# Attention, SoLU layer and expert layer in one kernel: PSUM banks of the packed values and the rank, order of VectorE's work, and place of some low parts

**Profiler page.** How to read it: one execution, slowest core, us unless ns; L and a number is a source line. 1 busy time by engine, 2 the same in 40 slices (tenths; PEclk the granted TensorE clock), 3 DMA queues, 4 the chain that set the end, 5 groups by cost and what they waited for, 6 DMA issues and landing times.

```text
span 940.2 us, 19772 instructions
## 1 busy us (share of the span) xinstructions
PE 892.0 (95%) x6476; PEld 821.7 (87%) x6477; DVE 561.0 (60%) x1405; ACT 418.4 (45%) x897; POOL 478.7 (51%) x737
## 2 busy tenths in 40 slices
PE   5979899999999999998989989999999999999998
PEld 3658788888888888888878989999999999999995
DVE  2665767776777767789895463364555554333731
ACT  3644455665555555565544122253433444222521
POOL 4241345445445534577776364455555656554552
PEclk9979999999999999999999989999999999999999
DMA  8602655555656543376543171153444435111111
GB/s 347 205 11 68 180 168 171 169 172 154 190 173 200 172 136 113 123 236 193 174 148 108 49 240 41 45 156 115 137 134 140 140 103 175 52 37 39 42 49 38
DMA packets 91026, 125.56 MB, mean 134 GB/s; under 512 B 47888, under 2 KB 68560, under 8 KB 90960
## 3 DMA queue, kind: packets, MB, share of 16 engines
q1 hardware_dynamic: 79216, 95.52, 32.7%
q0 software_dynamic: 11744, 29.22, 10.2%
HBM read 87.85 MB, written 36.85 MB: 133 GB/s over the span
## 4 chain that ended last, share of the span: by engine, by line
PE 56%; issue 21%; POOL 15%; DVE 4%; ACT 2%; DMA 1%; SPq 0%; POOLq 0%; ACTq 0%; DVEq 0%
PE ps L1926 21%; PE ps L1949 19%; PE ps L1876 6%; POOL zr L619 6%; POOL y_sorted L644 3%; PE ps L1838 2%; POOL small L608 1%; PE ps L1965 1%; PE ps L1809 1%; PE ps L1847 1%; POOL small L602 1%; PE ps L1747 1%; PE ps L1681 1%; DVE key L1257 1%; DMA kb<-k_t 1%
## 5 line engine op out<-in xcount | busy, mean ns | idle before, releaser
L1876 PE MATMUL ps<-w_out,zr 128*128 128x264 f32 (+1 forms) x1728 | 234.1, 289 | 0.4 <-ACT zr L876 0.4
L1876 PEld LDWEIGHTS ps<-w_out,zr 128*128 128x128 f32 x1728 | 218.7, 190 | 15.4 <-issue 11.4
L1926 PE MATMUL ps<-xr,W 128*128 128x288 f32 x1536 | 212.3, 300 | 4.6 <-DVE hT L1429 2.9
L1926 PEld LDWEIGHTS ps<-xr,W 128*128 128x128 f32 x1536 | 209.5, 192 | 5.1 <-DVE hT L1429 3.1
L1949 PE MATMUL ps<-hT,W 128*128 128x288 f32 x1440 | 194.6, 295 | 0.3 <-DVE hT L1429 0.3
L1949 PEld LDWEIGHTS ps<-hT,W 128*128 128x128 f32 x1440 | 192.8, 188 | 0.5 <-DVE hT L1429 0.5
L679 POOL DMA_INDIRECT out<-yb,idx_s x135 | 139.6, 1034 | 35.6 <-issue 31.3
L619 POOL TENSOR_TENSOR zr<-z_in,zr 128x1024 fp32r<-128x1024 f32 x34 | 80.9, 2379 | 109.0 <-ACT zr L876 109.0
L1429 DVE SCALAR_TENSOR_TENSOR hT<-ps,hT 128x288 fp32r<-128x288 f32 x128 | 57.0, 455 | 120.8 <-ACT hT L995 120.8
L1002 ACT ACTIVATE yb<-yt,gate_s 128x128 f32<-128x128 f32 x135 | 41.2, 389 | 156.7 <-DVE yt L1436 156.7
L589 POOL TENSOR_TENSOR small<-half 128x1 f32<-128x1 f32 x63 | 19.4, 309 | 144.6 <-ACT yb L1002 134.9
(11 more groups left out here) (250 smaller groups left out, 1344.4 us busy)
## 6 DMA issues: line engine op xcount, KB each, us to landing
raw_x<-w_exp SPq DMA_DIRECT2D x40, 512.0 KB, 5.0
z_blocks<-zt SPq DMA_DIRECT2D x34, 512.0 KB, 2.8
z_in<-z_blocks SPq DMA_DIRECT2D x136, 128.0 KB
vb<-v_t SPq DMA_DIRECT2D x16, 640.0 KB, 5.8
x_raw<-y_sorted POOLq DMA_DIRECT2D x64, 146.2 KB, 3.3
kb<-k_t SPq DMA_DIRECT2D x16, 576.0 KB, 4.6
qb<-q_t SPq DMA_DIRECT2D x144, 64.0 KB, 3.0
raw_e<-w_exp SPq DMA_DIRECT2D x8, 512.0 KB, 4.3
```

What stands on the lines that cost most here:

```text
L1876: mm = nc.tensor.matmul(ps[:, 4 + c, 0:cols], zr[:, a, k * P:(k + 1) * P], w_out[:, b, k, c, 0:cols], start=(n == 0), stop=(n == 3 * KF - 1))
L1926: mm = nc.tensor.matmul(ps[:, c % UB, 0:TW], W[:, a, k * F + c * P:k * F + (c + 1) * P], xr[:, b, k, :], start=(a + b + k == 0), stop=(b = ...
```

**Old kernel.**

| what | value |
|---|---|
| time, median of 3 runs | 944.6 us (941.87 to 944.83) |
| the profiled execution's own time, its span | 941.77 us, 940.2 us |
| TensorE busy | 892.0 us (95%) |
| VectorE busy | 561.0 us (60%) |
| GpSimd busy | 478.7 us (51%) |
| ScalarE busy | 418.4 us (45%) |
| chain that ended last | TensorE 56%, issue 21%, GpSimd 15%, VectorE 4% |

**Computes.**

```python
# B, H, S, DH = 8, 8, 576, 64; 32 packed rows per head; N = 4608 tokens, D = 512, F = 1024, E = 8
p_packed = sm_attn(p, k, v)                  # softmax attention of the 32 packed rows
x = sm_attn(q, p_packed, p_packed)           # -> [N, D]
h = x @ w_in
solu = h * softmax(h)
y = (layer_norm(solu) * g_ln) @ w_out        # [N, D]
logits = y @ w_gate
expert_idx = argmax(logits)                  # one expert per token
gate_w = softmax(logits)[expert_idx]
out = gate_w * (relu(y @ w1[expert_idx]) @ w2[expert_idx])
```

**Modification.** The packed values and their turned form leave the upper half of bank 6, which the scores use, for the bank that held the unit's turned exponentials (all units of that stretch but its first; the four before it stay where they were). The rank moves from bank 7, which the turned probabilities use, to bank 6. VectorE picks at the start of a turn and reads the rank behind `a_lo`. The low part of a turned tile (`z_lo`) is formed by VectorE in turns with no unit to pack or fold, and by GpSimd in the others. `first_hi` and `first_lo` come earlier in their turns, and at the border the hidden low parts of expert tiles 0 and 1 stand in a new order among the tables, the turns of rows and the scaling.

```diff
--- before.py
+++ after.py
@@ -251,7 +251,7 @@
         s_ps = ps[:, 6, 0:2 * P]
         a_ps = ps[:, 7, 0:2 * P]
         b_ps = ps[:, 5, :]
-        g_ps = ps[:, 7, :]
+        g_ps = ps[:, 6, :]
 
 
         constants_set, zeroed, small_weights_in, numbers_set, numbers_cast, blanks_set = map(
@@ -342,6 +342,10 @@
 
             return 1 if t == 2 else t - 2 if t > 3 else None
 
+        def z_on_pool(t):
+
+            return there(t) and (unit_at(t) is not None or m_at(t) is not None)
+
         def y_tile(t):
 
             return t - 2 if t > 2 else None
@@ -397,10 +401,10 @@
             return ps[:, k_bank(u), ET0:ET0 + P]
 
         def unit_packed(u):
-            return ps[:, k_bank(u) + 1, 0:P] if u < HP else ps[:, 6, 2 * P:3 * P]
+            return ps[:, 6, 2 * P:3 * P] if u == HP else ps[:, k_bank(u) + 1, 0:P]
 
         def unit_turned(u):
-            return ps[:, k_bank(u) + 1, P:2 * P] if u < HP else ps[:, 6, 3 * P:4 * P]
+            return ps[:, 6, 3 * P:4 * P] if u == HP else ps[:, k_bank(u) + 1, P:2 * P]
 
         def m_rows(u, part, s, cols):
 
@@ -713,9 +717,15 @@
             factor(0)
             for t in range(2, NT):
                 r = row_tile(t)
-                if t > 3:
+                if t > 3 and z_on_pool(t):
                     z_lo(t - 2)
+                if t == NT - 1:
+
+                    po.wait_ge(first_lo_done, NCH)
+                    nc.gpsimd.memset(small[:, 63:64], 0.0).then_inc(expert_lo_done, NCH)
                 factor(t - 1)
+                if 0 <= t - LAST < NCH:
+                    first_lo(t - LAST)
                 if (t + 1) % TPP == MIXED:
                     other_batch(t + 1)
                 if there(t + 1):
@@ -723,18 +733,11 @@
                 if r is not None:
                     place(r)
                     scatter_y(r)
-                if t == LAST + 6:
+                if t == LAST + 5:
                     first_x()
-                if 0 <= t - LAST < NCH:
-                    first_lo(t - LAST)
-            po.wait_ge(first_lo_done, NCH)
-
-            nc.gpsimd.memset(small[:, 63:64], 0.0).then_inc(expert_lo_done, NCH)
-            z_lo(NT - 2)
             factor(NT - 1)
             place(NT - 3)
             scatter_y(NT - 3)
-            z_lo(NT - 1)
             place(NT - 2)
             scatter_y(NT - 2)
             place(NT - 1)
@@ -968,6 +971,8 @@
                     k_pt(v)
                 if row_tile(t) is not None:
                     exp_l(row_tile(t))
+                if 0 <= t - LAST < NCH:
+                    first_hi(t - LAST)
                 if v is not None:
                     m_hi(v, 0)
                 exp_h(t)
@@ -982,8 +987,6 @@
                 else:
                     e_x_hi(0)
                 squares(t)
-                if 0 <= t - LAST < NCH:
-                    first_hi(t - LAST)
                 if y_tile(t) is not None:
                     copy_y(y_tile(t))
 
@@ -1060,8 +1063,10 @@
             for c in range(4, KF):
                 e_h_hi(0, c)
             e_x_hi(1)
+            e_h_hi(1, 0)
+            e_h_hi(1, 1)
             e_scale(0)
-            for c in range(KF):
+            for c in range(2, KF):
                 e_h_hi(1, c)
             e_x_hi(2)
             act.wait_ge(tables_done, 1)
@@ -1234,6 +1239,14 @@
                 dve.wait_ge(solu_done, t + 1)
                 wait(dve, z_stored, 16 * (t - 2))
                 nc.vector.transpose(zt[:], hbuf[:].rearrange("p (k j f) -> p j k f", k=KF, j=4)).then_inc(z_blocks_turned, 1)
+
+            def z_lo(t):
+
+                dve.wait_ge(z_hi_done, t + 1)
+                nc.vector.tensor_tensor(zr[:, 1, :].rearrange("p (k q t) -> p k q t", k=KF, q=4),
+                                        z_in[:].rearrange("p q k t -> p k q t"),
+                                        zr[:, 0, :].bitcast(F32).rearrange("p (k q t) -> p k q t", k=KF, q=4),
+                                        ALU.subtract).then_inc(z_lo_done, 1)
 
             def first_z_lo(t):
                 dve.wait_ge(z_hi_done, t + 1)
@@ -1381,29 +1394,21 @@
             for t in range(2, NT):
                 u, v = unit_at(t), m_at(t)
                 r = row_tile(t)
+                if r is not None:
+                    pick(r)
                 if keys_late(t):
-                    pick(r)
                     k_lo(v)
+                if there(t + 1):
                     max_s(t + 1)
-                else:
-                    if there(t + 1):
-                        max_s(t + 1)
-                    if t == 2:
-                        first_z_lo(1)
-                    if v is not None:
-                        k_lo(v)
-                    if r is not None:
-                        pick(r)
+                if t == 2:
+                    first_z_lo(1)
+                elif z_tile(t) is not None and t > 2 and not z_on_pool(t):
+                    z_lo(t - 2)
+                if v is not None and not keys_late(t):
+                    k_lo(v)
                 max_h(t)
                 if u is not None:
                     k_max(u)
-                if r is not None:
-                    read_rank(r)
-                if r == LEAD:
-                    lead()
-                if t == NT - 2:
-                    e_x_turn(0, x_first)
-                    first_meta(0, x_first)
                 if there(t + 1):
                     sum_s(t + 1)
                 if v is not None:
@@ -1416,9 +1421,16 @@
                     a_lo(t + 1)
                 else:
                     e_x_lo(0)
+                if r is not None:
+                    read_rank(r)
+                if r == LEAD:
+                    lead()
                 if u is not None:
                     k_sum(u)
                 z_turn(t)
+                if t == NT - 2:
+                    e_x_turn(0, x_first)
+                    first_meta(0, x_first)
                 if y_tile(t) is not None:
                     take_logits(y_tile(t))
                 if u is not None:
@@ -1606,12 +1618,14 @@
 
             lead_e = dve.value_load(lead_i[0:1, 0:1], min_val=0, max_val=E - 1)
             pick(NT - 3)
+            z_lo(NT - 2)
             read_rank(NT - 3)
             e_h_lo(0, 0)
             e_h_lo(0, 1)
             places()
             take_logits(NT - 2)
             pick(NT - 2)
+            z_lo(NT - 1)
             e_h_lo(0, 2)
             e_h_lo(0, 3)
             read_rank(NT - 2)
@@ -1623,28 +1637,31 @@
             e_h_lo(0, 6)
             dve.wait_ge(counted, 1)
             counts(lead_e)
+            e_h_lo(0, 7)
             tiles_by_expert(lead_e)
-            e_h_lo(0, 7)
             tile_inside()
             tile_rows()
             e_x_turn(1)
             first_meta(1)
             e_x_lo(1)
             expert_order(lead_e)
+            e_h_lo(1, 0)
             e_y_turn(0, 0)
             e_y_turn(0, 1)
+            e_y_turn(0, 2)
+            e_h_lo(1, 1)
+            e_y_turn(0, 3)
             tile_experts()
-            e_y_turn(0, 2)
+            e_h_lo(1, 2)
             e_x_turn(2)
-            e_y_turn(0, 3)
-            e_h_lo(1, 0)
+            e_h_lo(1, 3)
             tile_counts()
-            e_h_lo(1, 1)
+            e_h_lo(1, 4)
             e_meta(2)
-            e_h_lo(1, 2)
+            e_h_lo(1, 5)
             split_tiles()
-            for c in range(3, KF):
-                e_h_lo(1, c)
+            e_h_lo(1, 6)
+            e_h_lo(1, 7)
             dve.wait_ge(tables_done, 1)
             last_tile = dve.value_load(tab_x[0:1, E + 1:E + 2], min_val=N // TW - 1, max_val=TABW - 4)
             o, new, last = tile_flags(1)
@@ -1736,7 +1753,7 @@
                 c = u % HP
                 vb = units[buffer(u)][1]
                 pe.wait_ge(pack_exp_t, u + 1)
-                if u >= HP:
+                if u == HP:
 
                     pe.wait_ge(scores_shifted, t + 2)
                     pe.wait_ge(keys_kept, u)
@@ -1786,11 +1803,14 @@
                     pe.wait_ge(m_lo_done, 4)
                 wait(pe, scores_shifted, t)
 
-                if unit_at(t - 2) is not None:
-                    pe.wait_ge(pack_scaled, unit_at(t - 2) + 1)
-                if unit_at(t - 3) is not None:
-                    pe.wait_ge(keys_kept, unit_at(t - 3) + 1)
-                    pe.wait_ge(packed_lo, unit_at(t - 3) + 1)
+                if unit_at(t - 2) == HP:
+                    pe.wait_ge(pack_scaled, HP + 1)
+                if unit_at(t - 3) == HP:
+                    pe.wait_ge(keys_kept, HP + 1)
+                    pe.wait_ge(packed_lo, HP + 1)
+                wait(pe, rank_read, t - 4)
+                if t == LEAD + 5:
+                    pe.wait_ge(lead_known, 2)
 
                 def keys(b, j, e):
                     u = (t // TPP) * HP + 2 * j + (e ^ b)
@@ -1814,7 +1834,6 @@
                 pe.wait_ge(probs_done, t + 1)
                 if t == 0:
                     pe.wait_ge(m_lo_done, 4)
-                wait(pe, rank_read, t - 3)
```

(9 more changed lines are left out.)

**Outcome.** Run time went down by 0.91%.

The changed kernel takes 932.86 us (median of 5 runs, 932.29 to 935.59) against 941.87 us of the kernel before (5 runs, 939.53 to 944.83): the ratio is 0.9909, with a 95% interval of 0.9885 to 0.9934. The profiled execution took 932.84 us, its span is 931.0 us, 9.2 us less than before.

What follows compares the result with a forecast made beforehand. Up to about 500 us TensorE, nearly full, was taken to set the pace; 7.5 + 4 + 2.5 + 4 = 18 us from 944.6, with 2 held back for VectorE's longer queue, gave 928 us, range 918 to 941.

Steps and rivals of the forecast that it cites:

- The late tiles: Last quarter of token tiles: picking first and low part on VectorE remove most of ranking's 9.0 us waits, estimate 7.5.
- The border: Start of the second expert tile: its low parts come before other work, removing a 2.9 us wait, estimate 2.5.
- clock dips: Clocks of 0.89 over 30 us and 0.94 over 60 us lose 3.3 and 3.6 us; perhaps 4 returns.
- The packed part: Scores' bank: moving packed values out removes 5.2 us of waits, credited 4 since scores wait for the late rank reading.
- The prediction's way to end slower: Late rank reading delays next scores 0.5 us in some 30 tiles, 15 us; only border's 6.5 won: 953 us; slower 0.07.

**Why the prediction was right, and which terms were wrong.**

**The outcome.** The kernel took 932.9 us where 928 was forecast and 918 to 941 was the range: faster, by 9.0 us. The main cause is that TensorE hardly waits any more in two places: in tiles 28 to 35, where nothing is packed and the low parts are on VectorE (82.2 to 72.8 us; 9.0 us of idle time became 1.5), and at the border, between the down products of the first two expert tiles (32.0 to 25.6 us). 6.7 us of these 15.8 us were lost again in tiles 2 to 28.

**The late tiles: right in size, half right in the reason.** The prediction said that VectorE picks late because GpSimd's low part stretches its small operations, and credited 7.5 of 9.0 us of waits. Waits for the one-hot choice fell to 1.4 us, and the subtraction in the pick from 2.10 to 0.29 us. One tile of the kernel before (start us, us):

```profile
409.98 2.42 POOL L650 TENSOR_TENSOR W<-raw_e,W 128x1024 fp32r<-128x1024 f32 x1 [0.92 <-ACT W L905]
...
411.11 1.31 DVE L1257 SCALAR_TENSOR_TENSOR key<-lg,tok,rev 128x8 f32<-128x8 f32 x1
...
412.34 2.42 DVE L1260 TENSOR_SCALAR lgs<-lg,tok 128x8 f32<-128x8 f32 x1
412.36 2.37 POOL L619 TENSOR_TENSOR zr<-z_in,zr 128x1024 fp32r<-128x1024 f32 x1
```

The subtraction (L1260) ends at 414.76 us and GpSimd's low part at 414.73 us. The comparison ahead of it (L1257) met another operation of GpSimd, the split of the first expert's weights: these two end at 412.42 and 412.40 us. So two operations of GpSimd stretched the pick, and the change moved both, the low part to VectorE and the split to an earlier place. In the runs here a `tensor_scalar` on 128x8 values takes 0.17 to 0.23 us alone and up to 2.4 us when it meets a GpSimd operation on 128x1024. The Trainium skill gives a reason, in "SBUF — State Buffer", section "Who interferes with whom": VectorE's `tensor_scalar` in its two-port modes and GpSimd can want the same pair of ports, one holds it for its whole instruction, and the other is blocked. The ends of subtraction and low part, 0.03 us apart, agree with it; which mode so small an operation ran in no run here shows, and VectorE's record starts 0.02 us ahead of GpSimd's, so the starts do not tell which of the two held the ports.

But with the low parts on GpSimd again and the pick still first, the pick stayed short (its subtraction took 0.23 us on average) and the kernel took 944.7 us: then GpSimd's queue, with two operations of 2.4 us ahead of the probabilities, held TensorE by 10.6 us in these tiles (1.5 us in the changed kernel). With the pick alone put back the kernel took 943.3 us: the exponential of the logits, the split of the expert's weights and the probabilities behind it all came late. With either part missing the kernel was no faster than before (tiles 28 to 35 took 85.2 and 79.4 us). In both runs the split, in its new place ahead of the probabilities, is part of the loss. No run put it back where it was before, so what each of the three parts is worth by itself is not shown.

**The border: right, and under-sized.** Credited were 2.5 us for a wait of 2.9 us for the hidden low part, and a share of 4 us for clock dips. With the old order alone put back the kernel took 939.2 us, 6.3 us more; TensorE waited 3.8 us for the hidden low part, and the clock was 0.83 over the 20 us around it, where the changed kernel keeps 1.00.

**The packed part: the step that failed.** For moving the packed values out of the scores' bank the prediction credited 4 of 5.2 us of waits, so it held back 1.2 us for the late reading of the rank. The move is worth more: alone in the kernel before it takes tiles 2 to 26 from 302.6 to 296.4 us, and the kernel from 941.3 to 936.4 us. The late reading costs still more: the rank now shares the scores' bank, and VectorE reads it behind the whole chain of a folding turn (exponential, folded weights' low parts, low part of the turned probabilities), so the next scores wait 0.6 to 0.7 us in ten turns and once 1.6 us for the leading expert, 8.0 us in all. With the reading alone put back early the kernel took 920.0 us in place of 932.9, and the stretch 295.1 us in place of 306.2. Move and late reading together made the stretch 3.6 us longer, where 4 us were to be won. The prediction's way to end slower had this mechanism at about the right size for one turn (0.5 us), but in some 30 turns in place of ten.

**Not seen.** The earlier place of the split of the leading expert's weights had a price that the sum put at nothing. In tile 27 its first chunk had not landed: ScalarE waited 3.5 us for it, GpSimd's probabilities came late, TensorE stood 2.9 us and the clock fell to 0.93 over 24 us. With the split one turn later the kernel took 929.4 us, 3.5 us less.

The sum put too little on the border and on the packed values' bank, too little on the late rank reading, and nothing on the wait for the first chunk. These errors partly cancel, and so 928 came within 5 us. That closeness is partly luck: 16.6 us were to be won and 9.0 were, and the time that the forecast started from, 944.6 us, lies 2.7 us above the 941.9 us that the same kernel's five runs gave.

**What to carry to other kernels.**

Where two users share a PSUM bank, the reader that frees it belongs where its data are ready, not behind the longest chain of its engine: moving a bank saved 4.9 us here, and one late read of 128x8 values in the other user's way cost 12.8 us. When an operation goes to another engine, look at both queues it touches: here, with the low parts given back to GpSimd, VectorE's pick stayed short, and the loss came from GpSimd's queue ahead of work that TensorE waits for. Before work is put earlier in a turn, check that its first data are there by then.

**What the runs showed of the hardware.**

A wait of TensorE costs more than its length. With the rank read early the stretch of tiles 2 to 26 is 11.1 us shorter, while the waits removed are 8.0 us. On the chain of waits the eight score matmuls behind such a wait take 1.07 us (from 198.87 us) and without one 0.84 us:

```profile
194.47 0.84 PE ps L1829 x8
```

Without a wait the first of them started 0.17 us ahead of the modelled end of the matmul before it; behind the wait it started 0.65 us after that end. From the start of the output product ahead of the scores to the start of the hidden layer behind them the same work takes 3.70 us with the wait of 0.65 us and 2.81 us without. Eleven times 0.23 us is 2.5 of the other 3.1 us. The rest is not traced.

The place where VectorE is blocked moves with the order: the 128x8 addition to the row sums took 0.17 us before, 0.88 us on average after, and 1.53 us with the pick late; in these two kernels it was longer than 0.19 us only where it ran beside GpSimd's part of the weights' split. In the changed kernel this costs little. Of the 1.5 us of waits for probabilities between 417 and 490 us, 0.16 us stands behind such an addition. The other 1.35 us stands behind GpSimd's queue, which issues the first expert tile's loads (2.55 us from 470.29 us) and then does its part of the split (2.38 us from 474.38 us); the addition in that tile took 0.17 us.
